# First MLP begun behind the first attention chunk, with the later chunks between its tiles

## The diff under test

The first MLP gets four groups: chunk 0 alone (256 tokens), chunks 1 and 2 (512), chunks 3 and 4 (512), chunk 5 (256), each of 12 tiles. It starts when chunk 0 is through the attention. The work of the chunks 1 to 5 is cut in 8 steps, and every engine runs them at fixed places between tiles (two places a tile; `START` and `STEP_AT`). The gates are worked out in four parts; chunk 0's cumulated gates are spread over the partitions by matmuls with a unit column instead of by DRAM; the sigmoid becomes an exponential and a reciprocal. Most attention buffers are single, and each chunk's weights are loaded when the chunk before has read them. In PSUM, the first MLP has one bank for each of the products a and b (banks 0 and 1, used again by each tile) and three for its output (2 to 4), and attention has 5 to 7. The first MLP's output is transposed: output rows of 128, 128 and 64 by tokens, 8 matmuls of the group's width in place of 12 of 320 columns, and no transposes follow. ScalarE now makes the high parts of the first MLP's weights. The second MLP keeps 3 groups of 512 tokens and 20 matmuls a tile. The core of the diff:

```diff
-TG = T // NG
-NI = TG // P
+CT = B * L
...
+SPANS1 = ((0, 1), (1, 2), (3, 2), (5, 1))
+N2 = NCH // 2
+NI = 4
+TG = NI * P
+TILES1 = len(SPANS1) * NT1
+TILES = TILES1 + N2 * NT2
+LAG = 2
+EXTRA = 6
+TAIL = 2
...
+START = {1: 4, 2: 14, 3: 26, 4: 36, 5: 50}
+STEP_AT = (0, 1, 2, 3, 4, 5, 6, 8)
+GATES_AT = {3: 2, 10: 3}
...
+def step_at(place):
+    for c, first in START.items():
+        for n, at in enumerate(STEP_AT):
+            if first + at == place:
+                return c, n
+    return None
...
+def weights_at(place):
+    for c, first in START.items():
+        if first - 3 <= place <= first:
+            return c, place - first + 3
+    return None
...
+            def load_rest(c):
+
+                sp.wait_ge(a_out, 16 * part_of(c))
+                sp.wait_ge(yt_ready, 2 * c)
+                sp.dma_start(wexp[:], a_scratch[c:c + 1].to_broadcast([P, BH, L])).then_inc(abc_in, 16)
+                sp.wait_ge(e_out, 16 * part_of(c))
                 for b in range(B):
+                    sp.dma_start(qdec[half(b)],
+                                 e_scratch[c:c + 1, H * b:H * (b + 1)].to_broadcast([D, H, L])).then_inc(eab_in, 16)
+                sp.wait_ge(up_ready, c)
+                sp.dma_start(tok[:], tok_d[c]).then_inc(tok_in, 16)
...
+            pe.wait_ge(consts, CONSTS)
+            scores(0, 0)
+            pe.wait_ge(pre, 4)
+            for n in range(4):
+                hs = quarter(n)
+                for h in range(hs.start, hs.stop):
+                    ins = nc.tensor.matmul(banks[:, h // HU, h % HU * L:(h % HU + 1) * L],
+                                           ident[0:BH, h:h + 1].to_broadcast([BH, P]), a_cum[:, 0:L],
+                                           start=True, stop=True)
+                ins.then_inc(abc_ready, 1)
+                if n == 0:
+                    turn_gates(0)
+            pe.wait_ge(per_step_ready, 1)
+            scores(0, 1)
+            weighted_sum(0, 0)
+            weighted_sum(0, 1)
+            transpose_y(0, 0)
+            transpose_y(0, 1)
+            update(0)
+            turn_gates(1)
+            transpose_x0(0)
+
+            def project_in(t):
+                if t.j == 0:
+                    if t.layer == 0:
+                        pe.wait_ge(xs_ready, 2 * t.end_chunk)
+                    else:
+                        groups = [n for n, (first, chunks) in enumerate(SPANS1) if first < t.end_chunk]
+                        pe.wait_ge(xs1_ready, KC * (groups[-1] + 1))
+                pe.wait_ge(w_ready, t.j + 1 + (NT1 if t.layer else 0))
+                w = (w2_slot if t.layer else w1_slot)(t.j)
+                terms = [(0, 0, 0), (1, 0, 0), (0, 1, 1), (1, 1, 1), (0, 0, 3), (0, 1, 4), (0, 2, 2), (1, 2, 2)]
+                for a in range(1 if t.layer else 2):
+                    if t.n:
+                        if t.layer == 0 and a == 1:
+                            pe.wait_ge(gate_done, t.n)
+                        elif t.layer == 0 or t.n == TILES1:
+                            pe.wait_ge(copy_done, t.n)
+                        else:
+                            pe.wait_ge(gate_done, t.n - 1)
+                    for n, (part, kc, xi) in enumerate(terms):
+                        ins = nc.tensor.matmul(banks[:, t.j % 2 if t.layer else a, 0:t.size],
+                                               w[:, part, (a * KC + kc) * P:(a * KC + kc + 1) * P],
+                                               xs[:, xi, t.cols], start=(n == 0), stop=(n == len(terms) - 1))
+                    ins.then_inc(b_done if a else a_done, 1)
+
+            def project_out(t):
+                pe.wait_ge(low_done, t.n + 1)
+                w = (w2_slot if t.layer else w1_slot)(t.j)
+                o0 = (1 if t.layer else 2) * KC * P
+                high, low = hh[:, t.n % 3], hl[:, t.n % 3]
+                if t.layer == 0:
+
+                    if t.j == 0:
+                        if t.g:
+                            pe.wait_ge(xs1_ready, KC * t.g)
+                        else:
+                            pe.wait_ge(per_step_ready, 2)
+                    for kc in range(KC):
+                        o = o0 + kc * P
+                        if kc < 2:
+                            pairs = ((w[:, 0, o:o + P], high), (w[:, 1, o:o + P], high), (w[:, 0, o:o + P], low))
+                        else:
+                            mix = wmix[:, t.j].rearrange("p k n -> p (k n)")
+                            pairs = ((mix, high), (mix, low))
+                        for n, (lhs, rhs) in enumerate(pairs):
+                            ins = nc.tensor.matmul(banks[:, OT + kc, 0:t.size], lhs, rhs[:, 0:t.size],
+                                                   start=(t.j == 0 and n == 0),
+                                                   stop=(t.last and n == len(pairs) - 1))
+                        if t.last and kc < 2:
+                            ins.then_inc(ot_ready, 1)
+                    ins.then_inc(p2_done, 1)
+                    return
...
+            def attention(place):
+                if place in GATES_AT:
+                    turn_gates(GATES_AT[place])
+                due = step_at(place)
+                if due:
+                    c, n = due
+                    if n == 0 or n == 2:
+                        scores(c, n // 2)
+                    elif n == 1 and c < NCH - 1:
+                        update(c)
+                    elif n == 3 or n == 4:
+                        weighted_sum(c, n - 3)
+                    elif n == 5 or n == 6:
+                        transpose_y(c, n - 5)
+                    elif n == 7:
+                        transpose_x0(c)
+
+            for t in [Tile(n) for n in range(TILES)]:
+                project_in(t)
+                if t.layer == 0:
+                    attention(2 * t.n)
+                if t.n >= LAG:
+                    project_out(Tile(t.n - LAG))
+                if t.layer == 0:
+                    attention(2 * t.n + 1)
+            for n in range(TILES - LAG, TILES):
+                project_out(Tile(n))
```

More of the change, by code:

```diff
@@ L36, with part_of, __init__ @@
 TOKW = BH * D + BH * DV
-GROWS = 48
-ROW_W, ROW_WST = 0, 32
-CONSTS = 8
+CONSTS = 2
+SPANS1 = ((0, 1), (1, 2), (3, 2), (5, 1))
[7 more added lines that the diff above has]
+TAIL = 2
+PARTS = ((0, 1), (1, 2), (2, 3), (3, 6))
+START = {1: 4, 2: 14, 3: 26, 4: 36, 5: 50}
+STEP_AT = (0, 1, 2, 3, 4, 5, 6, 8)
+GATES_AT = {3: 2, 10: 3}
+GATES_BANK = (7, 4, 7, 5)
+def part_of(c):
+    return [n for n, (first, end) in enumerate(PARTS) if first <= c < end][0]
+def step_at(place):
[9 more added lines that the diff above has]
+    return None
+class Tile:
+    def __init__(self, n):
+        self.n = n
+        self.layer = 0 if n < TILES1 else 1
+        self.g, self.j = divmod(n, NT1) if n < TILES1 else divmod(n - TILES1, NT2)
+        self.last = self.j == (NT2 if self.layer else NT1) - 1
+        first, self.chunks = (2 * self.g, 2) if self.layer else SPANS1[self.g]
+        self.end_chunk = first + self.chunks
+        self.size = self.chunks * CT
+        self.cols = slice(first * CT, self.end_chunk * CT)
 def build(nc, gates_d, qk_d, tok_d, o_d, w1_d, w2_d, out_d):
@@ L66, in build @@
[L66 to L76, removed]
+        under_xs = ExitStack()
@@ L105, in build @@
+        tok_in = sem("tok_in")
+        o_in = sem("o_in")
+        abc_in = sem("abc_in")
+        eab_in = sem("eab_in")
+        raw_in = [sem(f"raw_in{p}") for p in range(2)]
         a_out = sem("a_out")
         e_out = sem("e_out")
[L107 to L111, removed]
@@ L151, in build, with s_bank, yt_bank, y_bank @@
         p2_done = sem("p2_done")
+        ot_ready = sem("ot_ready")
+        rest_copied = sem("rest_copied")
+        rest_added = sem("rest_added")
+        xh1_done = sem("xh1_done")
+        xs1_ready = sem("xs1_ready")
         out_ready = sem("out_ready")
         out_copied = [sem(f"out_copied{n}") for n in range(2)]
[L154 to L157, removed]
+        y_stored = sem("y_stored")
         f_gate, i_gate = gates[:, 0, :], gates[:, 1, :]
[L161 to L165, removed]
-            return ap.rearrange("p (c t) -> p c t", t=L)
[L168 to L175, removed]
+        OT = 2
+        OUT = (5, 6, 7, 4)
+        def s_bank(c, j, b):
+            return (4, 7)[b] if c == 0 and j == 1 else 5 + b
+        def yt_bank(c, j):
+            return j if c == 0 else (7, 5)[j]
+        def y_bank(c, j):
+            return 2 + j if c == 0 else 6 + j
+        UP = 7
+        XT = 5
+        def quarter(n):
+            first = H * (n % 2) + HU * (n // 2)
+            return slice(first, first + HU)
+        def span(part):
+            first, end = PARTS[part]
+            return slice(first * L, end * L)
+        def by_chunk(ap):
+            return ap.rearrange("p (c t) -> p c t", t=L)
+        def chunk_cols(c):
+            return slice(c * CT, (c + 1) * CT)
+        def k_tok():
```

(229 more changed lines are left out.)

851 lines of the change are left out of this document (365 added, 486 removed).

## The program it belongs to

```python
def _attn_ref(q, k, v, i_gate, f_gate, o_gate):
    ...
    for t in range(S):
        m_new = np.maximum(f_gate[:, :, t] + m, i_gate[:, :, t])
        f_stab = np.exp(f_gate[:, :, t] + m - m_new)
        i_stab = np.exp(i_gate[:, :, t] - m_new)
        m = m_new
        C = f_stab[:, :, None, None] * C + i_stab[:, :, None, None] * np.einsum('bhd,bhe->bhde', vt, kt)
        n = f_stab[:, :, None] * n + i_stab[:, :, None] * kt
        h_tilde = np.einsum('bhde,bhe->bhd', C, qt)
        nq = np.einsum('bhd,bhd->bh', n, qt)[:, :, None]
        denom = np.maximum(np.abs(nq), 1.0)
        o = 1.0 / (1.0 + np.exp(-o_gate[:, :, t]))
        y[:, :, t] = o * h_tilde / denom

x = attn_out.transpose(0, 2, 1, 3).reshape(B * S, H * D)     # 1536 x 320
x = ((x @ w_a) * (x @ w_b)) @ w_out                          # d_ff 1536
h = x @ w_in                                                 # d_ff 2048
out = np.maximum(0.01 * h, h) @ w_out2
```

## Where the time went without the edit

| | before |
|---|---|
| median of 3 runs (lowest to highest) | 479.24 us (478.47 to 479.76) |
| profiled execution: time, span | 479.98 us, 478.3 us |
| TensorE matmul busy (share of the span) | 438.4 us (92%) |
| VectorE, ScalarE, GpSimd busy | 171.8, 150.4, 135.9 us |
| mean granted TensorE clock | 0.968 |
| DMA | 32.91 MB, mean 69 GB/s |

### One profiled run, no edit

One profiled execution on the slowest core, in us unless ns is written; L12 is line 12 of the kernel. 1 busy time (PEld: TensorE's weight loads), 2 busy tenths in 40 slices (PEclk: granted clock), 3 DMA queues, 4 the chain that ended last, 5 costly groups with the idle time before them and its releaser, 6 DMA issues.

```text
span 478.3 us, 6855 instructions
## 1 busy us (share of the span) xinstructions
PE 438.4 (92%) x2800; PEld 388.1 (81%) x2800; DVE 171.8 (36%) x271; ACT 150.4 (31%) x312; POOL 135.9 (28%) x101
## 2 busy tenths in 40 slices
PE   0357895899999999999999999999999999999996
PEld 0346684788888888888888888899999899899896
DVE  7123444354335223222241222623334333343333
ACT  1574441533211122211141212522233232242232
POOL 8136625789998000000006445400000000000000
PEclk9998676799999999999999999999999999999999
DMA  6698862024443000000002211000001000010001
GB/s 206 212 325 263 283 233 90 2 93 141 140 125 121 32 0 1 1 2 0 1 0 70 82 62 60 32 1 0 2 0 56 1 1 0 1 55 1 0 2 56
DMA packets 9067, 32.91 MB, mean 69 GB/s; under 512 B 1036, under 2 KB 2764, under 8 KB 7788
## 3 DMA queue, kind: packets, MB, share of 16 engines
q1 hardware_dynamic: 9036, 32.48, 20.6%
HBM read 30.41 MB, written 2.06 MB: 68 GB/s over the span
## 4 chain that ended last, share of the span: by engine, by line
PE 79%; DVE 0%; issue 0%; ACT 0%; DVEq 0%
PE banks L753 46%; PE banks L775 31%; PE banks L788 1%; PE banks L721 1%; PE banks L699 0%; PE banks L688 0%; PE banks L709 0%; PE banks L663 0%; DVE hidden_low L600 0%; ACT a_copy L425 0%; DVE x L611 0%; DVE hidden L591 0%; DVEq L599 0%; DVEq L586 0%
## 5 line engine op out<-in xcount | busy, mean ns | idle before, releaser
L753 PE MATMUL banks<-x_parts,w_slots_high 128*128 128x512 f32 x648 | 157.2, 391 | 0.0
L753 PEld LDWEIGHTS banks<-x_parts,w_slots_high 128*128 128x128 f32 x648 | 119.4, 188 | 22.4
L425 ACT ACTIVATE a_copy<-banks 128x512 f32<-128x512 f32 x84 | 50.3, 599 | 265.7 <-PE banks L753 265.7
L775 PE MATMUL banks<-w_slots_high,hidden_high 128*128 128x320 f32 x432 | 95.7, 308 | 0.3 <-DVE hidden_low L600 0.3
L775 PEld LDWEIGHTS banks<-w_slots_high,hidden_high 128*128 128x128 f32 x432 | 74.4, 188 | 4.6 <-DVE hidden_low L600 0.6
L588 DVE TENSOR_TENSOR hidden<-banks,a_copy 128x512 f32<-128x512 f32 x36 | 24.9, 692 | 133.2 <-ACT a_copy L425 133.2
L591 DVE SCALAR_TENSOR_TENSOR hidden<-banks,a_copy 128x512 f32<-128x512 f32 x48 | 33.2, 692 | 107.6 <-ACT a_copy L425 107.5
L775 PE MATMUL banks<-w_slots_high,hidden_low 128*128 128x320 f32 x216 | 66.7, 309 | 0.0
L600 DVE TENSOR_TENSOR hidden_low<-hidden,hidden_high 128x512 fp32r<-128x512 f32 x84 | 63.4, 754 | 0.1
L431 ACT ACTIVATE hidden_high<-hidden 128x512 fp32r<-128x512 f32 x84 | 52.3, 623 | 0.3 <-DVE hidden L591 0.3
L753 PE MATMUL banks<-x_parts,w_slots_low 128*128 128x512 f32 x216 | 52.3, 392 | 0.0
(11 more groups left out here) (79 smaller groups left out, 385.9 us busy)
## 6 DMA issues: line engine op xcount, KB each, us to landing
w_raw<-w SPq DMA_DIRECT2D x12, 544.0 KB, 3.6
weights<-a_scratch SPq DMA_DIRECT2D x6, 1024.0 KB, 10.6
w_raw<-w SPq DMA_DIRECT2D x16, 352.0 KB, 2.8
tok_buf<-tok SPq DMA_DIRECT2D x6, 656.0 KB, 7.0
qk_buf<-qk SPq DMA_DIRECT2D x12, 320.0 KB
o_sigmoid<-og SPq DMA_DIRECT2D x2, 960.0 KB, 8.9
out<-x SPq DMA_DIRECT2D x6, 320.0 KB, 2.3
ea_rows_spread<-e_scratch SPq DMA_DIRECT2D x10, 160.0 KB
```

The costliest lines, as they stand in the source:

```text
L425: act.activation(acp[:, j % 2], banks[:, 2 * (j % 2), :], ACT.Identity).then_inc(copy_done, 1)
L753: ins = nc.tensor.matmul(out, lhs, rhs, start=(n == 0), stop=(n == len(pairs) - 1))
L775: ins = nc.tensor.matmul(banks[:, OUT + i, 0:DM], h[:, j % NHB, t], w[:, part, o0:o0 + DM], start=(j == 0 and n == 0), stop=(j == G.tiles ...
```

## Forecast, written ahead of the run

TensorE was taken to wait in turn until the first MLP matmul at 101.62 us, then to be full; start 30 + chunks 42 + MLP 378.5 + stalls 12 = 462.5 us of span, about 464 us of time, range 449 to 481.

## Measured

Slower: a run takes 6.0% more time than it did.

The changed kernel takes 508.97 us (median of 4 runs, 507.56 to 510.91) against 479.5 us for the kernel before in the same session: 1.0601 times the time before, 95% interval 1.0531 to 1.0672. It is slower by 6%; the forecast was 464 us.

A forecast was written before the change was run, and what follows sets the result against it.

The forecast's parts named there:

- the stalls term: New TensorE waits while 256-token tiles run, for raw weight loads, ScalarE's and GpSimd's splits and the single weights buffer: 12 us.
- start: Time until the first MLP's first tile, the whole chain of chunk 0: 30 us, 71 us earlier than before.
- MLP: TensorE's time from the first MLP matmul to the end of the span: about 378.5 us, before 376.7.
- the chunks' TensorE time: TensorE's own work for five of six attention chunks, put into the full stage: about 42 us at full clock.
- if the denser stream holds: Condition on the chunks' 42 us: the denser TensorE stream keeps the full clock.
- The transposes between the MLPs: Between first and second MLP: these transposes, 0.8% of the chain, fall away.
- chunk 0 no longer waits for DRAM: In the start: chunk 0's weights no longer wait from 18.07 to 23.08 us for the way through DRAM.
- the way to a slower kernel that was named: First group bound by loads and in-order engines, clock at 0.73, 256-column matmuls no cheaper than 320: about 488 us; slower 0.16.

## Looking back

### Why the prediction was wrong

The change moves the attention of five of six chunks between the tiles of the first MLP. The prediction was 464 us; the kernel took 508.97 in place of 479.5.

**The main cause** is the first group: 12 tiles of 256 tokens with the attention of two chunks between them. TensorE has 52.1 us of work there and the group takes 91.7. It is paced by VectorE's queue, in which the subtractions and products of the tiles and the steps of the attention stand in one row; two kinds of instruction in it are slow. VectorE's subtraction of the hidden high part, with both inputs in SBUF, was held up while GpSimd read SBUF, mostly for its subtractions of the weights (12 of VectorE's took 23.0 us); with GpSimd's subtractions replaced by setting zeros the 12 took 5.7 us, the group 76.6 and the kernel 489.5. The reciprocal grew from 16 to 320 columns and takes 2.15 us twice a chunk, with the chunk's transposes waiting behind it; without it the kernel took 496.6 us and the group 84.0. Without both it took 478.4 us, 1.0007 times the kernel before (0.9982 to 1.0031). These two explain 30.6 us: all by which the change is slower than the kernel before (29.5), and two thirds of the 45 by which it missed the forecast.

**The step that failed** is the stalls term of the sum, which was start plus MLP plus the chunks' TensorE time plus stalls. It allowed 12 us, for raw weight loads, for ScalarE's and GpSimd's splits and for the single weights buffer. In the first group TensorE idled 24.1 us, on VectorE for all but 0.3, and 15.5 us more went to the clock, which the sum had taken as full: 39.6 us in place of 12. The loads that it was meant for cost little: ScalarE waited once, 3.1 us, for raw weights, and TensorE 0.3 us for the copies behind them. What the sum put at nothing is VectorE's queue: it took it that where TensorE is the busy engine, the chain of a chunk (exponentials, mask, products, scores, sums, copy, transpose, reciprocal, x, transpose, split) fits beside the tiles.

Beside short tiles it does not fit, beside long ones it does. In the group behind the first, with 512 tokens, two chunks and four reciprocals, TensorE is busy 82.42 of 82.42 us. With groups of 512 only, and chunk 1 ahead of the first tile, the first group too lost only 2.9 us to idling, with four reciprocals (8.6 us) in it and 8 us in which GpSimd's reading held VectorE's instructions up. A chunk alone took 33.6 us from end to end in that run; six tiles of 256 tokens with a chunk's own matmuls give 6 x 2.88 + 9.75 = 27 us, six of 512 give 42. The comparison fits, but it is not a proof: the 33.6 us contain two reciprocals, 4.5 us of holds, the gates of the later chunks and TensorE at a granted clock of 0.50. In the kernel before, too, GpSimd's subtractions lay in the first MLP with tiles of 512, one of VectorE's subtractions took 2.19 us in place of 0.68,

```profile
153.09 2.19 DVE L600 TENSOR_TENSOR hidden_low<-hidden,hidden_high 128x512 fp32r<-128x512 f32 x1
```

and TensorE was busy without a gap. There the holds of this subtraction were 6 us in all and cost nothing; in the first group of the changed kernel they were 17 us, and without them the group was 15 us shorter.

**The clock.** The sum had the full clock "if the denser stream holds" it. It did not in the first group (granted 0.80) and did in the next (0.99). TensorE had just waited 5.3 us when the 16 matmuls of a 256-token tile took 3.78 us, at 1.2 GHz (granted clock 0.50 from 52.25 to 56.03 us); in the last group, after no wait, they took 2.08, at 2.4 GHz (granted 1.00):

```profile
51.73 0.59 PE L814 MATMUL banks<-ea_last,half_sel 16*128 16x8 f32 x2 [5.31 <-DVE ea_last L601]
52.25 3.78 PE L934 MATMUL banks<-x_parts,w_slots 128*128 128x256 f32 x16
...
300.20 2.08 PE L934 MATMUL banks<-x_parts,w_slots 128*128 128x256 f32 x16
```

As the idle time of the group fell, the granted clock rose: 24.1 us and 0.80 in the changed kernel, 17.9 and 0.81 without the reciprocal, 14.0 and 0.86 with zeros, 11.1 and 0.90 with both. So the slow clock here goes with the waits; no run changes it alone. The Trainium skill, "TensorE: Matmul & The Clock Gate", section "HAM oscillation — how this bites in real kernels", says that idle gaps between bursts of matmuls bring the half clock back; the trace agrees.

**The start.** 30 us were forecast, 38.58 came. The run with zeros gained 3.1 of the 8.6 us (VectorE was no longer held by GpSimd: a scan of 128 columns took 0.46 us in place of 2.49), the run without the reciprocal 4.1; without both the first tile started at 29.93 us. That is the forecast's figure, but in a kernel that leaves work out; the estimate had neither term.

**Smaller terms.** Two chunks cost TensorE about 19.5 us at the full clock, not 16.8, and all five nearly 48, not 42. The transposes between the MLPs fell away, but the second MLP still takes 181.7 us, as before: TensorE waits 2.1 us at the handover for the split of the last output, and the next 8 matmuls of 512 columns take 2.90 us in place of 2.00. By the traces, of the 45 us of the miss the first group has 28, the start 9, the chunks' cost 6 and the rest 3.

**What was right.** A 256-token tile takes 2.88 us (2.88 forecast), a 512-token tile 5.44 (5.47). That chunk 0 no longer waits for DRAM held too. Of the way to a slower kernel that was named (488 us, a first group bound by loads and by engines that work in order, at a low clock, with dear 256-column matmuls), the first group, its clock and the engines in order were right, though VectorE was not named; the loads and the dear matmuls were not, and 509 us is beyond it.

**What stays open.** With both cuts the group still takes 70.4 us in place of 52. Its 11.1 us of idling are spread over steps of the gates that come too late for their use (6.2 us), ScalarE's copies behind a block of raw weights (3.8) and the last split of a chunk (1.1); none of them was tried alone. Nor was the low clock, the other 7 us. So the last third of the miss is not shown by a run.

### What to carry to other kernels

When work is moved into a stage in which one engine is full, adding up that engine's time is not enough: read the in-order queues of the other engines for what now stands in front of what, and as a first estimate compare the end-to-end time of the moved chain, alone, with the time of the tiles that it is laid between. Holds and slow instructions that cost at most 2.9 us beside tiles of 512 tokens were on the path beside tiles of 256, and the waits were paid again by matmuls at a low clock (15.5 us on top of 24.1). Before GpSimd and VectorE work side by side, look for VectorE instructions with two SBUF inputs on the path.

### What the runs showed of the hardware

VectorE's held subtraction did not get in between the first five of six GpSimd instructions in a row, q's product, the subtractions and a mask: it stood 6.40 us, though it needs 0.43, and ended 0.34 us after the sixth had begun. Beside a GpSimd instruction that only sets zeros it took 0.43 us. A reciprocal of 128x320 took 2153 ns and one of 128x16 253 ns, about 6.3 ns a column ((2153 - 253) / 304), while the product on as many columns took 491 ns. And two cuts in VectorE's queue, worth 19.5 and 12.4 us alone, added up to within 1.3 us.
